# Scale, mask, diagonal and weight pieces put in another order in a fused linear attention and two-layer MLP kernel

**Profiler page.** One profiled execution on the slowest core, in us unless ns is written; L12 is line 12 of the kernel. 1 busy time (PEld: TensorE's weight loads), 2 busy tenths in 40 slices (PEclk: granted clock), 3 DMA queues, 4 the chain that ended last, 5 costly groups with the idle time before them and its releaser, 6 DMA issues.

```text
span 925.3 us, 15107 instructions
## 1 busy us (share of the span) xinstructions
PE 914.7 (99%) x6400; PEld 747.7 (81%) x6400; DVE 369.3 (40%) x611; ACT 329.0 (36%) x648; POOL 180.3 (19%) x163
## 2 busy tenths in 40 slices
PE   8989999999999999999999999999999999999997
PEld 6778888888888888888888888888888888888886
DVE  8655434524442543333222243343343343343332
ACT  6544323333323233233222343333333333333332
POOL 4975201210111111000755570000000000000000
PEclk9999999999999999999999999999999999999999
DMA  9644103121112122032311120100100200100001
GB/s 291 203 137 129 52 36 103 53 86 52 53 58 80 52 76 80 35 92 80 111 44 59 63 68 1 52 17 1 69 1 0 69 1 23 47 0 1 35 1 37
DMA packets 24043, 56.60 MB, mean 61 GB/s; under 512 B 2336, under 2 KB 8096, under 8 KB 23968
## 3 DMA queue, kind: packets, MB, share of 16 engines
q1 hardware_dynamic: 19568, 46.90, 16.1%
q10 hardware_dynamic: 4400, 8.65, 2.4%
HBM read 46.11 MB, written 9.44 MB: 60 GB/s over the span
## 4 chain that ended last, share of the span: by engine, by line
PE 94%; DMA 2%; DVE 1%; POOL 1%; ACT 0%; issue 0%; SPq 0%; DVEq 0%; POOLq 0%
PE up_ps L682 30%; PE up_ps L764 21%; PE acc_ps L696 15%; PE acc_ps L778 11%; PE att_ps L778 11%; PE att_ps L574 2%; DMA w_raw<-in_moe_w_b 1%; PE att_ps L637 1%; PE att_ps L642 1%; PE att_ps L606 1%; PE att_ps L623 1%; DMA first_rk<-in_rk_turned 1%; DMA w_raw<-in_moe_w_a 1%; POOL w_up L243 1%; PE att_ps L631 1%; DVE rkT L986 0%
## 5 line engine op out<-in xcount | busy, mean ns | idle before, releaser
L682 PE MATMUL up_ps<-x_cut,w_up 128*128 128x512 f32 x1296 | 307.9, 391 | 0.5 <-ACT tmp L874 0.4
L682 PEld LDWEIGHTS up_ps<-x_cut,w_up 128*128 128x128 f32 x1296 | 241.7, 188 | 54.1 <-issue 3.2
L882 ACT ACTIVATE g_cut<-tmp 128x512 fp32r<-128x512 f32 x168 | 106.2, 632 | 212.7 <-DVE tmp L1093 140.0
L1101 DVE SCALAR_TENSOR_TENSOR g_cut<-tmp,g_cut 128x512 fp32r<-128x512 f32 x168 | 124.0, 738 | 119.3 <-ACT g_cut L882 119.3
L696 PE MATMUL acc_ps<-g_cut,w_down 128*128 128x512 f32 x648 | 157.3, 390 | 0.0
L696 PEld LDWEIGHTS acc_ps<-g_cut,w_down 128*128 128x128 f32 x648 | 121.2, 188 | 26.0 <-issue 0.8
L1095 DVE SCALAR_TENSOR_TENSOR tmp<-tmp,up_ps 128x512 f32<-128x512 f32 x96 | 66.1, 688 | 183.0 <-ACT tmp L876 183.0
L876 ACT ACTIVATE tmp<-up_ps,three 128x512 f32<-128x512 f32 x96 | 66.2, 690 | 171.1 <-PE up_ps L764 171.1
L1093 DVE TENSOR_TENSOR tmp<-tmp,up_ps 128x512 f32<-128x512 f32 x72 | 49.5, 688 | 175.7 <-PE up_ps L682 175.6
L764 PE MATMUL up_ps<-x_cut,w_up 128*128 128x512 f32 x432 | 105.7, 389 | 0.0
L764 PE MATMUL up_ps<-x_cut,w_in_first 128*128 128x512 f32 x432 | 105.4, 389 | 0.0
(11 more groups left out here) (112 smaller groups left out, 560.0 us busy)
## 6 DMA issues: line engine op xcount, KB each, us to landing
nat<-in_natural SPq DMA_DIRECT2D x20, 704.0 KB, 6.0
rkT<-in_rk_turned SPq DMA_DIRECT2D x20, 448.0 KB, 3.9
w_raw<-in_moe_w_out SPq DMA_DIRECT2D x28, 192.0 KB, 2.3
layer_out_T<-stage ACTq DMA_DIRECT2D x6, 768.0 KB, 3.3
x_cut<-layer_out_T SPq DMA_DIRECT2D x6, 768.0 KB, 4.4
outT<-stage ACTq DMA_DIRECT2D x5, 768.0 KB, 3.3
w_raw<-in_moe_w_in SPq DMA_DIRECT2D x12, 256.0 KB, 4.8
first_rk<-in_rk_turned SPq DMA_DIRECT2D x4, 448.0 KB, 7.2
```

The costliest lines, as they stand in the source:

```text
L682: mm = pe.matmul(up_ps[:, m, :], w_up[i // PB][:, a, m, c, cols], x_cut[:, t % 2, b, c, :], start=(z == 0), stop=(z == len(order) - 1))
L882: nc.scalar.activation(g_cut[:, n % GR, HI, :], tmp[:, n % 2, :], ACT.Copy, scale=1.0 if n < TILES * N1 else 1.0 / 6.0).then_inc(s_gh, 1)
L1101: dve.scalar_tensor_tensor(out=lo, in0=tmp[:, n % 2, :], scalar=1.0 if n < TILES * N1 else 1.0 / 6.0, in1=hi.bitcast(F32), op0=ALU.mult, o ...
```

**Old kernel.**

| | us |
|---|---|
| time, median of 3 runs | 925.64 (924.75 to 926.79) |
| the profiled execution, its own time | 927.11 |
| its span in the profile | 925.3 |
| TensorE (PE) busy | 914.7 (99%) |
| VectorE (DVE) busy | 369.3 (40%) |
| ScalarE (ACT) busy | 329.0 (36%) |
| GpSimd (POOL) busy | 180.3 (19%) |

**Task.**

```python
for t in range(S):                                  # r, k, v: 4 batches, 8 heads, 768 steps, 48 wide
    cur = np.einsum('bhd,bhe->bhde', u[None] * kt, vt)
    y[:, :, t] = np.einsum('bhd,bhde->bhe', rt, state + cur)
    state = w[None, :, :, None] * state + np.einsum('bhd,bhe->bhde', kt, vt)
x = y.transpose(0, 2, 1, 3).reshape(3072, 384)
x = (x @ w_a * (x @ w_b)) @ w_out                   # 384 -> 1536 -> 384
h = x @ w_in2                                       # 384 -> 2048
out = (h * np.clip(h + 3.0, 0.0, 6.0) / 6.0) @ w_out2   # 2048 -> 384
```

**Patch.** In front of each mask VectorE now scales the next chunk, one slot earlier than before and ahead of the mask instead of behind it. In slots 4 and 5 of the first tile ScalarE sets the two halves of chunk 4's diagonal in front of the slot's weight piece instead of behind it. Piece 13 moves from slot 1 to slot 2 on all engines that walk through the pieces (load, high part, low part); on ScalarE slot 2 comes behind the copy of the second group (`first`), slot 1 in front of it.

```diff
@@ -249,7 +249,8 @@
 
         def pieces_at(slot):
 
-            return range(EARLY + slot + (slot > 2), min(EARLY + slot + 1 + (slot >= 2), LAYER1))
+            first, end = EARLY + slot + (slot > 2) - (slot == 2), EARLY + slot + 1 + (slot >= 2) - (slot == 1)
+            return range(first, min(end, LAYER1))
 
         def slot_b(i):
             return slot_a(i) + 1
@@ -837,12 +838,12 @@
                 copy_scale(act)
                 for m in range(BEFORE, EARLY):
                     cut_high(act, m)
+            if t == 0 and slot in (4, 5):
+                diagonal(act, B, slot - 4)
             for m in pieces_at(slot) if t == 0 else ():
                 if m == FIRST_OF_G2:
                     act.wait_ge(s_delta, B)
                 cut_high(act, m)
-            if t == 0 and slot in (4, 5):
-                diagonal(act, B, slot - 4)
             if (q := chunk_of(t, slot, 3)) is not None:
                 x_high(act, q, True)
             for half in range(2):
@@ -1066,9 +1067,9 @@
                 next_state(dve, 2)
                 next_state(dve, 3)
             if (q := chunk_of(t, slot, 0)) is not None:
+                if q + 1 < CHUNKS:
+                    scale(dve, q + 1)
                 mask(dve, q)
-            if (q := chunk_of(t, slot, 1)) is not None and q + 1 < CHUNKS:
-                scale(dve, q + 1)
             if (q := chunk_of(t, slot, 3)) is not None:
                 x_low(dve, q, True)
                 if q + 1 < CHUNKS:
```

**Effect.** About level: a run takes 0.24% less time than it did.

| | before | after |
|---|---|---|
| time, median of 12 runs each, us | 925.26 (922.95 to 926.88) | 922.82 (921.44 to 924.58) |
| the profiled execution, its own time, us | 927.11 | 924.52 |
| its span, us | 925.3 | 922.7 |

The ratio of the times is 0.9976, with a 95% interval of 0.9965 to 0.9987: faster by 0.24%, or 2.4 us by the medians, where 4.0 were forecast.

A forecast was written before the change was run, and what follows sets the result against it. The prediction had TensorE working without a break from about 41 us but for one stop. Removing its 2.33 us and 1.7 us of low clock, with 0 from the rest, gave -4.0 us, 921.6 us; it predicted 921.7 us, range 920.6 to 923.9.

The forecast's parts named there:

- the stop: TensorE's wait before chunk 5's weights, from 46.4 to 48.71 us; all 2.33 us were to go.
- the mask done 1.7 us ahead of TensorE: On VectorE, scale, mask and state copies end at 46.5 us; the mask is done at 44.7, before TensorE asks at 46.4.
- the rival: Chunk 5's scale load lands some 4 us later, holding mask and state too; stop and low clock stay: 925.6 us.
- the low clock behind the stop: Granted clock of 0.68 over 5.30 us after the stop; its 1.7 us of lost matmul time go with the stop.
- The forecast sum: The stop's 2.33 us and the low clock's 1.7 us both go: -4.0 us, 921.6 us.
- the piece moved behind the copy of the second group: Frees no more than 0.4 us of one TensorE wait, which VectorE's next product takes back: worth 0.

**Why the kernel got faster, and by less than forecast.**

The main cause: TensorE used to stop in front of the weights of chunk 5, about 47 us into the run, because VectorE's scale of that chunk stood behind a mask, the mask behind ScalarE's diagonal, and the diagonal behind a weight piece whose load took some 9 us. In the changed kernel the weights of chunk 5 start without a wait, where three traces of the kernel before show 2.33, 2.27 and 1.30 us. From the weights of chunk 4 to those of chunk 5 the changed kernel takes 8.18 us, the kernel before 10.58, 10.52 and 9.55. Part of the executions of the kernel before also lost time to a lower clock behind the stop, 1.7 us in each of the two longer cases; the trace of the changed kernel shows none, and the mean granted clock of its 12 executions was 0.998 or more.

The steps of the prediction, one by one:

- That the stop is the only place where the change acts on TensorE, and that it goes: right. The forecast had the mask done 1.7 us ahead of TensorE and no wait left; in the trace it was done at 46.2 us, 1.8 us ahead of TensorE's start at 47.97, and nothing waited. That the margin was forecast to within 0.1 us is partly luck: the forecast gave the moved scale 1.56 us, and it took 2.31 us beside GpSimd, while it could begin 0.6 us sooner than forecast when that is counted from the start of this execution's weights of chunk 4. The load that the scale needs took 8.8 us against 9.7 us before, so the rival, a load that lands 4 us late and holds scale and mask, didn't come.
- That the low clock behind the stop goes with it: right as a mechanism. After the waits of 2.33 and 2.27 us the granted clock fell to the lower of its two levels (0.50 from 51 to 53 us in the first trace, which is 1.2 GHz), at a cost of 1.7 us each. In the changed kernel it stayed at 1.00, and so it did behind the wait of 1.30 us. The Trainium skill, page "TensorE: Matmul & The Clock Gate", section "What's actually happening", has the engine at either 1.2 or 2.4 GHz by how busy it has been; the traces agree, with 0.50 and 1.00 as the granted shares.
- The size: missed. The forecast sum took -2.33 and -1.7 us as if every execution paid them, and gave -4.0; by the medians it was -2.4 us. The term that was mis-sized is the stop, clock included: it is worth 4.0 us in executions of 927 us and only 1.3 us, with no clock lost, in one of 923.75 us. The trace that the sum was read from is of an execution of 927.11 us, above all three times measured beside it (924.75 to 926.79), and that stood in the table. The executions bear this out: of 63 of the kernel before whose clock is known, 19 had a mean granted clock of 0.997 or less, as the two traced ones with the low clock had, and took 926.9 us on average; the other 44 took 924.4 us. The changed kernel's 12 took 923.0 us on average, none with a clock under 0.998. That is 3.9 us less than the 19 and 1.4 us less than the 44.
- What was not foreseen: without the stop, what happens ahead of it may count. In the trace after, a half of the up projection's second group waited 1.17 us and started 1.64 us later than in the first trace before. How often that happens isn't known from one trace; with the two state copies that stood in its way moved behind the product it waits for, the wait was gone from the trace, but the highest times weren't lower (927.84 us). So it isn't shown that this wait is what part of the median went to.
- That the piece moved behind the copy of the second group is worth 0: right within what was measured. With that piece put back the ratio was the same, 0.9976 (0.9963 to 0.9988) against 0.9976 (0.9965 to 0.9987). But the reason given, that it frees up to 0.4 us of one TensorE wait, isn't borne out: that wait, 0.36 us in the first trace before and absent from the lists of the two others, was 0.59 us in the trace after.
- What the prediction didn't say: the two reorderings are worth the same gain, not one half each. With only the diagonals moved the ratio was 0.9980 (0.9969 to 0.9991), with only the scale moved 0.9975 (0.9964 to 0.9985), and the wait was gone in both traces. The first frees the mask 2.4 to 3.1 us earlier, counted from chunk 4's weights, so that all that follows is early enough; the second does the scale in the very time in which VectorE waited for the diagonal, which left 0.27 us of that wait.

**What to carry to other kernels.**

Before a sum is made of waits in one trace, set the profiled execution's own time against the measured times: where it lies above all of them, its waits are likely long ones, and the gain for the median is likely smaller. The mean granted clock of each timed execution gives a hint of how many of them pay for a low clock. A stop that ends with a load, or with a VectorE step whose two operands are in SBUF beside a busy GpSimd, differs in length from one execution to the next, and the clock may add to it in some and not in others. Where one step stands behind several others in order, moving any one of them may be enough; try each alone before both are kept.

**What the runs showed of the hardware.**

- The same stop was followed by a low clock in some executions and not in others: waits of 2.33 and 2.27 us by 1.7 us of lost matmul time each, a wait of 1.30 us by none. Three traces are too few to say what decides it.
- VectorE's scale of chunk 5 (a product with two operands in SBUF) took 1.23 us in the one trace where GpSimd's step of that moment had only 0.03 us to go when it began. In the seven others it took 1.35 to 2.31 us and ended 1.08 or 1.09 us after the end of the GpSimd step it had found under way. In the changed kernel that was a subtraction from 41.90 to 43.65 us, and the scale ran from 42.42 to 44.73 us. GpSimd pays in the other order: in that one trace its next step began 0.11 us behind the scale and took 1.97 us, and the same step took 0.99 us in the two other traces of the kernel before.
- VectorE's first low part, also with two operands in SBUF, ended 0.54 to 0.56 us after the GpSimd subtraction it had found under way, in all eight traces. In six of them that was a subtraction with 0.3 to 0.4 us to go, and the low part took 0.86 to 0.97 us; GpSimd's next subtraction then took 1.45 to 1.47 us and not 1.00. In the two others GpSimd's next subtraction had just started, 0.03 and 0.07 us before the low part, which took 1.53 and 1.48 us. The Trainium skill, page "SBUF — State Buffer", section "SBUF: two separate sides", has such a pair share a port under a lock that whoever is first keeps for the whole instruction; the traces agree in both orders, for the low part and for the scale.
- Those two traces are of the two traced kernels in which weight piece 13 stands in the later slot. They are also the two in which ScalarE had waited longest for the load of the pieces ahead of that low part, 1.41 and 0.94 us against at most 0.74 us in the six others, and that load stands ahead of every step that was moved. So nothing in the traces shows how the move could cause it, and the times with the piece put back are the same; whether it is chance isn't settled.
